# Attention, channel mix and gated convolution: the second stage's weight parts move from GpSimd to VectorE and ScalarE

## The edit

The low parts of w_in are made on VectorE, and three of its hi parts move from VectorE to ScalarE. w_out gets a buffer of its own (`wo_raw`) and is loaded after the last w_r product; its hi parts are made on ScalarE and its low parts on VectorE, one block of 128 columns at a time, each after the w_v products of that block. The split of the first x2 on VectorE moves from slot 2 to slots 5 to 8 of the last half. GpSimd keeps only the two combinations there.

```diff
--- before.py
+++ after.py
@@ -146,6 +146,7 @@
         mix = ExitStack()
         with ExitStack() as late:
             ws_raw = sb("ws_raw", [P, 4, PT, DF // 2], F32, late)
+            wo_raw = sb("wo_raw", [P, FT, DM], F32, late)
         xT = sb("xT", [P, KT, 1 + S], stack=mix)
         diff = sb("diff", [P, KT, HALF], stack=mix)
 
@@ -215,7 +216,7 @@
         w1_hi_act, w1_hi_dve, w_lo_done = sem("w1_hi_act"), sem("w1_hi_dve"), sem("w_lo_done")
         wi_loaded = [sem(f"wi_loaded{i}") for i in range(KT)]
         ws_made, wa2_hi_done, ws_hi_done, wi_lo_done = sem("ws_made"), sem("wa2_hi_done"), sem("ws_hi_done"), sem("wi_lo_done")
-        wo_loaded = [sem(f"wo_loaded{i}") for i in range(FT // (DF // DM))]
+        wo_loaded = sem("wo_loaded")
         wo_hi_done, wo_lo_done = sem("wo_hi_done"), sem("wo_lo_done")
         wv_hi_dve, wv_lo_dve = sem("wv_hi_dve"), sem("wv_lo_dve")
 
@@ -259,8 +260,7 @@
 
         weights1 = (parts(wk_v, wk_raw, wa_hi, wa_lo, 1) + parts(wr_v, wr_raw, wr_hi, wr_lo, per)
                     + parts(wv_v, wv_raw, wb_hi, wb_lo, per))
-        weights_out = parts(wo_v, wv_raw, wb_hi, wb_lo, per)
-        W1, WO = len(weights1), len(weights_out)
+        W1 = len(weights1)
 
         WV_POOL = (FT // per) // 2
         W1_POOL = W1 - WV_POOL
@@ -478,10 +478,10 @@
             load_x2(0)
             store_x2(B - 1, 0)
 
-            sp.wait_ge(tile_done, TILES * NH)
-            for i in range(WO):
-                src, raw_w, _, _ = weights_out[i]
-                sp.dma_start(raw_w, src).then_inc(wo_loaded[i], 16)
+            sp.wait_ge(tile_done, TILES * (NH - 1) + FT + KT)
+            sp.wait_ge(k2_done, FT * NH)
+            for f in range(0, FT, per):
+                sp.dma_start(wo_raw[:, f:f + per], wo_v[:, f:f + per]).then_inc(wo_loaded, 16)
             store_x2(B - 1, 1)
             for b in range(B):
                 if b + 1 < B:
@@ -587,24 +587,8 @@
             for m in range(FT):
                 low_k2(NH - 1, m)
 
-            pool.wait_ge(ws_made, len(SUMS))
-            for i, op in enumerate(LOWS[:3]):
-                pool.wait_ge(wa2_hi_done, i + 1)
-                nc.gpsimd.tensor_tensor(part_of_wi(wi_lo, op), part_of_wi(wi_raw, op), wi_hi[:, op].bitcast(F32),
-                                        ALU.subtract).then_inc(wi_lo_done, 1)
-
-            pool.wait_ge(tile_done, TILES * (NH - 1) + FT + KT)
-            for i, op in enumerate(LOWS[3:]):
-                at = SUMS.index(op)
-                pool.wait_ge(ws_hi_done, i + 1)
-                nc.gpsimd.tensor_tensor(ws_lo[:, at], ws_raw[:, at], wi_hi[:, op].bitcast(F32),
-                                        ALU.subtract).then_inc(wi_lo_done, 1)
             combine(B - 1, 0)
             combine(B - 1, 1)
-            for i in range(WO):
-                _, raw_w, hi, lo = weights_out[i]
-                pool.wait_ge(wo_hi_done, i + 1)
-                nc.gpsimd.tensor_tensor(lo, raw_w, hi.bitcast(F32), ALU.subtract).then_inc(wo_lo_done, 1)
 
         @block.tensor
         def _(pe):
@@ -950,7 +934,7 @@
             for b in range(B):
                 project_in(b)
                 if b == 0:
-                    pe.wait_ge(wo_lo_done, WO)
+                    pe.wait_ge(wo_lo_done, KT)
                 project_out(b)
 
         @block.scalar
@@ -1010,6 +994,13 @@
                 act.wait_ge(w1_loaded[i], 16)
                 nc.scalar.copy(hi, raw_w).then_inc(w1_hi_act, 1)
 
+            def high_w_out(n):
+
+                cols = slice(P * n, P * n + P)
+                act.wait_ge(wo_loaded, 16 * FT // per)
+                act.wait_ge(tile_done, TILES * (NH - 1) + FT + KT + n + 1)
+                nc.scalar.copy(wb_hi[:, :, cols], wo_raw[:, :, cols]).then_inc(wo_hi_done, 1)
+
             act.sem_inc(xk_hi_done, KT)
             act.sem_inc(xr_hi_done, KT)
             load_rows(act, 0, 1, False)
@@ -1053,6 +1044,12 @@
                     if h and slot in (1, 3):
                         high_xr(h, slot - 1)
                         high_xr(h, slot)
+                    if h == NH - 1 and slot == FT + 1:
+                        act.wait_ge(tile_done, TILES * (NH - 1) + FT)
+                        for t in range(KT):
+                            act.wait_ge(wi_loaded[t], 16)
+                        for op in LOWS[:3]:
+                            nc.scalar.copy(wi_hi[:, op], part_of_wi(wi_raw, op)).then_inc(wa2_hi_done, 1)
                     if slot >= 1:
                         mlp(h, slot - 1)
                     if h < NH - 1:
@@ -1064,6 +1061,8 @@
                         high_w1(WR_IN + (0 if slot == 5 else 2))
                     if h == 0 and slot in (9, 10, 11, 12):
                         high_w1(slot - 9)
+                    if h == NH - 1 and slot in (FT + KT + 3, FT + KT + 5, FT + KT + 7):
+                        high_w_out((slot - FT - KT - 3) // 2)
                     if h == NH - 1 and slot in (10, 11, 12, 13):
                         i = slot - 10
                         op = LOWS[3 + i]
@@ -1098,6 +1097,8 @@
                 def first_tap(q):
                     act.wait_ge(h_done, FT * b + q + 1)
                     act.wait_ge(a_done, READS_A * (GROUPS * b + q // 2 + 1))
+                    if b == 0 and q == 0:
+                        act.wait_ge(wo_lo_done, KT)
 
                     wait(act, gf_done, FT * b + max(q + 1 - GRING, 0))
                     m = tile_of(q)
@@ -1125,6 +1126,8 @@
                     nc.scalar.copy(x2_hi[:, x0:x1], x2_raw[:, x0:x1]).then_inc(x2_hi_done, 1)
 
                 copy_first(0)
+                if b == 0:
+                    high_w_out(KT - 1)
                 relu_11(0)
                 relu_12(0)
                 first_tap(0)
@@ -1331,6 +1334,15 @@
                 nc.vector.tensor_tensor(x2_lo[:, x0:x1], x2_raw[:, x0:x1], x2_hi[:, x0:x1].bitcast(F32),
                                         ALU.subtract).then_inc(x2_lo_done, 1)
 
+            def low_w_in(op, raw_w):
+                nc.vector.tensor_tensor(low_of(op), raw_w, wi_hi[:, op].bitcast(F32), ALU.subtract).then_inc(wi_lo_done, 1)
+
+            def low_w_out(n):
+                cols = slice(P * n, P * n + P)
+                dve.wait_ge(wo_hi_done, n + 1)
+                nc.vector.tensor_tensor(wb_lo[:, :, cols], wo_raw[:, :, cols], wb_hi[:, :, cols].bitcast(F32),
+                                        ALU.subtract).then_inc(wo_lo_done, 1)
+
             def sum_w(op, x, y, how):
                 nc.vector.tensor_tensor(ws_raw[:, SUMS.index(op)], x, y, how).then_inc(ws_made, 1)
 
@@ -1430,11 +1442,12 @@
                     if h < NH - 2 and slot in (12, 14, 16, 18):
                         turn(h + 2, h % 2, (slot - 12) // 2)
                     if not ahead:
-                        if slot == 2:
-                            for k, (x0, x1) in enumerate(PIECES):
-                                dve.wait_ge(x2_loaded[k], 16)
-                                nc.vector.tensor_copy(x2_hi[:, x0:x1], x2_raw[:, x0:x1]).then_inc(x2_hi_done, 1)
-                                low_x2(0, k)
+                        if 5 <= slot < 5 + len(PIECES):
+                            k = slot - 5
+                            x0, x1 = PIECES[k]
+                            dve.wait_ge(x2_loaded[k], 16)
+                            nc.vector.tensor_copy(x2_hi[:, x0:x1], x2_raw[:, x0:x1]).then_inc(x2_hi_done, 1)
+                            low_x2(0, k)
                         if slot == FT + 1:
                             a11, a12, a22 = (part_of_wi(wi_raw, op) for op in (A11, A12, A22))
                             a21 = wi_raw[:, 0:PT, DF // 2:DF]
@@ -1448,19 +1461,22 @@
                             sum_w(S2, ws_raw[:, SUMS.index(S1)], a11, ALU.subtract)
                             dve.wait_ge(ws_made, 3)
                             sum_w(S4, a12, ws_raw[:, SUMS.index(S2)], ALU.subtract)
-                        if FT + 2 <= slot < FT + 5:
-                            op = LOWS[slot - FT - 2]
-                            nc.vector.tensor_copy(wi_hi[:, op], part_of_wi(wi_raw, op)).then_inc(wa2_hi_done, 1)
+                        if slot == FT + 2:
+                            for i, op in enumerate(LOWS[:3]):
+                                dve.wait_ge(wa2_hi_done, i + 1)
+                                low_w_in(op, part_of_wi(wi_raw, op))
+                            dve.wait_ge(tile_done, TILES * (NH - 1) + FT + KT)
+                            for i, op in enumerate(LOWS[3:]):
+                                dve.wait_ge(ws_hi_done, i + 1)
+                                low_w_in(op, ws_raw[:, SUMS.index(op)])
+                        if slot in (FT + KT + 5, FT + KT + 7):
+                            low_w_out((slot - FT - KT - 5) // 2)
+            low_w_out(2)
             gate_v(NH - 1, KT - 1)
 
             dve.wait_ge(wi_lo_done, MULTS)
             for n in (0, S + 1):
                 nc.vector.memset(hbuf[:, :, n:n + 1], 0.0).then_inc(pads, 1)
-
```

(10 more changed lines are left out.)

## What the kernel has to compute

```python
# attention, per head: 32-wide local masks (heads 0-3) or stride-32 masks (heads 4-7)
attn = softmax(where(mask, q @ k.T / 8, -1e9)) @ v          # B=4, H=8, S=576, D=64
x = heads side by side                                      # (4, 576, 512)
# channel mix
xk = mu_k * x + (1 - mu_k) * x_prev;  xr = mu_r * x + (1 - mu_r) * x_prev
k = relu(xk @ w_k)                                          # w_k (512, 1024)
x = sigmoid(xr @ w_r) * (k * k @ w_v)                       # w_r (512, 512), w_v (1024, 512)
# gated convolution
h = relu(x @ w_in)                                          # w_in (512, 1024)
gate = sigmoid(conv of h along the sequence, 3 taps per channel)
out = (h * gate) @ w_out                                    # w_out (1024, 512), all float32
```

## The kernel as it stood

| | |
|---|---|
| median of 3 runs | 533.67 us (532.89 to 534.2) |
| profiled execution | 530.84 us, span 529.0 us |
| TensorE matmul busy | 512.2 us, 97% |
| VectorE busy | 379.7 us, 72% |
| ScalarE busy | 307.3 us, 58% |
| GpSimd busy | 163.4 us, 31% |
| mean granted TensorE clock | 0.987 |

### One profiled run, no edit

The page is one execution under the profiler, slowest core; times in us unless marked ns, Lnnn a source line. Parts: engine busy times, 40 slices in busy tenths (PEclk is TensorE's granted clock), DMA queues, the critical chain, the costliest instruction groups (busy, mean ns, idle before and its releaser), DMA issues.

```text
span 529.0 us, 15222 instructions
## 1 busy us (share of the span) xinstructions
PE 512.2 (97%) x6106; PEld 471.8 (89%) x6106; DVE 379.7 (72%) x891; ACT 307.3 (58%) x827; POOL 163.4 (31%) x182
## 2 busy tenths in 40 slices
PE   8899999999999999999999898869999999999997
PEld 6577999999999999999999898858898889889985
DVE  4769996667657576657755972998769927995890
ACT  3489288296394592790971740537457627854752
POOL 8029973261031550132531859740000000000000
PEclk9899999999999999999999999979999999999999
DMA  9973334263242452431308005204204030401002
GB/s 208 239 228 60 70 89 66 74 146 70 78 67 57 109 106 47 92 65 37 114 2 336 27 2 178 94 1 156 81 0 158 1 100 1 156 29 53 1 1 99
DMA packets 102171, 46.24 MB, mean 87 GB/s; under 512 B 91476, under 2 KB 91604, under 8 KB 102100
## 3 DMA queue, kind: packets, MB, share of 16 engines
q1 hardware_dynamic: 97150, 37.62, 27.7%
q0 software_dynamic: 2208, 6.98, 3.7%
q10 hardware_dynamic: 2742, 0.66, 0.8%
HBM read 32.26 MB, written 12.98 MB: 86 GB/s over the span
## 4 chain that ended last, share of the span: by engine, by line
PE 89%; DVE 5%; POOL 3%; issue 1%; ACT 1%; DVEq 0%; ACTq 0%; POOLq 0%
PE ps L930 19%; PE ps L775 9%; PE ps L776 8%; PE ps L777 8%; PE ps L826 6%; PE ps L827 6%; PE ps L828 6%; PE ps L873 5%; PE ps L875 5%; PE ps L876 5%; PE ps L761 5%; PE ps L638 3%; PE ps L700 2%; DVE gf L1506 2%; PE ps L681 2%
## 5 line engine op out<-in xcount | busy, mean ns | idle before, releaser
L552 POOL TENSOR_TENSOR k_lo<-k,k_hi 128x288 fp32r<-128x288 f32 x64 | 60.0, 947 | 118.3 <-ACT k_hi L988 118.2
L873 PE MATMUL ps<-x_hi,wi_hi 128*128 128x288 f32 x224 | 68.0, 304 | 8.3 <-ACT p1s L1079 5.6
L826 PE MATMUL ps<-k_hi,wb_hi 128*128 128x288 f32 x256 | 76.0, 297 | 0.0
L827 PE MATMUL ps<-k_lo,wb_hi 128*128 128x288 f32 x256 | 75.5, 295 | 0.0
L828 PE MATMUL ps<-k_hi,wb_lo 128*128 128x288 f32 x256 | 75.4, 295 | 0.0
L875 PE MATMUL ps<-x_lo,wi_hi 128*128 128x288 f32 x224 | 67.8, 303 | 0.0
L775 PE MATMUL ps<-xk_hi,wa_hi 128*128 128x288 f32 x224 | 67.0, 299 | 0.0
L776 PE MATMUL ps<-xk_lo,wa_hi 128*128 128x288 f32 x224 | 66.1, 295 | 0.0
L777 PE MATMUL ps<-xk_hi,wa_lo 128*128 128x288 f32 x224 | 66.0, 295 | 0.0
L930 PE MATMUL ps<-wb_hi,g_hi 128*128 128x512 f32 x144 | 57.1, 397 | 0.0
L930 PE MATMUL ps<-wb_lo,g_hi 128*128 128x512 f32 x144 | 57.0, 396 | 0.0
(11 more groups left out here) (131 smaller groups left out, 1294.1 us busy)
## 6 DMA issues: line engine op xcount, KB each, us to landing
x_raw<-x2d SPq DMA_DIRECT2D x12, 576.0 KB, 5.9
x2d<-xt POOLq DMA_DIRECT2D x8, 576.0 KB, 3.8
out_dram<-ob SPq DMA_DIRECT2D x16, 256.0 KB, 2.1
raw<-in_q_dram SPq DMA_DIRECT2D x96, 36.0 KB, 2.0
raw<-in_k_dram SPq DMA_DIRECT2D x96, 36.0 KB, 1.9
x2d<-x2s SPq DMA_DIRECT2D x4, 576.0 KB, 3.2
wk_raw<-in_moe_w_k_dram SPq DMA_DIRECT2D x4, 512.0 KB, 7.6
wv_raw<-in_moe_w_v_dram SPq DMA_DIRECT2D x4, 512.0 KB, 5.9
```

The costliest lines, as they stand in the source:

```text
L552: nc.gpsimd.tensor_tensor(k2_lo[:, m], k2[:, m % K2RING], k2_hi[:, m].bitcast(F32), ALU.subtract).then_inc(k2_done, 1)
L826: nc.tensor.matmul(dst, wb_hi[:, f, cols], k2_hi[:, f, :], start=(f == 0), stop=False)
L827: nc.tensor.matmul(dst, wb_hi[:, f, cols], k2_lo[:, f, :], start=False, stop=False)
L873: nc.tensor.matmul(dst, w_hi, x2_hi[:, x, kk], start=(not more and kk == 0), stop=False, skip_group_check=more)
```

## On the chip

The changed kernel took 516.66 us (median of 4 runs, 515.64 to 517.33); the kernel before, with one run more, 533.28 us (532.56 to 534.2). Times and ratios leave out executions in the chip's slower state, more than 1.5% above the fastest of the same kernel, as three of ten were in one experiment. The traced executions stand closer together: 517.33 against 530.84 us, spans 515.5 against 529.0 us, 13.5 us.

A forecast was written before the change was run, and what follows sets the result against it. TensorE was held up through VectorE and ScalarE by GpSimd's low parts. Removing 12.3 us of waits and low clock, plus 1 us short waits, less 1.7 us new waits, gives 11.6 us: 522.0 us, range 518.5 to 526.5.

The forecast's parts named there:

- TensorE's long pause: TensorE's 5.0 us wait for p1s, traced to two VectorE gate products taking 9.71 us while GpSimd made w_out's low parts.
- TensorE's wait for them: Second stage: TensorE waits 1.6 us for ws_lo, the low parts of w_in; the change was to remove it.
- a wait of TensorE for low parts of a w_r operand: Before the second stage: TensorE waits 1.7 us for xr_lo; splitting x behind the xr_lo operations was to end it.
- 5.6 + 1.6 us of waits: TensorE's waits for p1s (5.6 us, 5.0 at once) and for ws_lo (1.6 us), both to be removed.
- 3.4 us of low clock: After the long pause, TensorE's granted clock of 0.58 from 352 to 360 us loses 3.4 us of full-speed work.
- 1 us of short waits: Further short TensorE waits of the same groups, estimated at 1 us more to be gained.
- the eleven VectorE operations: Weight operations added on VectorE, 1.21 us each, 13.3 us; seven fall into idle time beside w_v products, three nearly so.
- 1.7 us of new waits: TensorE waits expected from the added VectorE operations and GpSimd's last combines meeting VectorE's operations, a cost of 1.7 us.
- The forecast way to a slower kernel: All eleven operations precede gates and sums: 13.3 us of TensorE wait, clock loses 3.4 us again, 538 us; slower 0.03.

## Afterwards

### Why the prediction was right in its mechanism and too small in its sum

**The main cause, foreseen.** The prediction said that TensorE's long pause came from two gate products on VectorE (the multiplication of h by its gate) that took 9.71 us because GpSimd was making the low parts of w_out at the same time. It did, and taking them from GpSimd is the main cause of the gain of 16.6 us. With these low parts cut to one element each and all else left in place, the gate products took 1.42 us and the kernel 522.03 against 532.19 us, 10.2 us less; by the traces 9.0 us of this lie in the second stage, between its first product and the first w_out product, and 0.9 us ahead of it, where the edit changes nothing. The Trainium skill (SBUF — State Buffer, section "SBUF: two separate sides") says that a VectorE operation with two SBUF inputs and a GpSimd operation that reads SBUF share a port pair as "an exclusive lock, not a bandwidth split", held for the whole instruction. This case's traces agree that the operation that comes second is held up. In length they go further: with the low parts cut into 32 instructions of 0.44 us, one gate product still lasted 12.97 us, over all of them and not over one.

**The low parts of w_in, right, but not a term of its own.** The prediction booked 1.6 us for TensorE's wait for them. Their move alone, on the kernel before, won nothing (532.59 against 532.19 us), because the w_out low parts then fell on a convolution step ahead of the sums that TensorE waits for, and its longest pause grew from 5.0 to 10.1 us. The change without this part took 525.62 us, with it 516.66: there the w_in low parts on GpSimd and the new w_out low parts on VectorE held each other up, TensorE waited 7.7 us and its clock stood at 0.50 for 10 us. So the move of the w_out parts pays without the move of the w_in parts (together with the later split of x2 6.0 us, 525.62 against 531.63 us), and the move of the w_in parts pays only behind it (8.1 us by the spans of the traces). The sum of single waits could not show that.

**The order of the x2 split, right inside the change only.** The prediction booked 1.7 us for a wait of TensorE for low parts of a w_r operand, which a later split of x2 was to end. The wait is gone, and inside the change the second stage starts 1.8 us earlier, though traces without the later split differ among themselves by as much. Alone, the same move cost 4 us (536.14 against 532.19 us): four low parts of w_in came 1.9 us later, and the w_out low parts hit a convolution step, with a pause of 10.6 us.

**The terms of the stage, mis-sized.** The second stage, from its first product to the first w_out product, took 35.7 us before. Its 168 matmuls start 0.132 us apart at the full clock, 22.2 us in all, so 13.5 us were lost there. For these the prediction had 5.6 + 1.6 us of waits, 3.4 us of low clock and 1 us of short waits, 11.6 us. It counted one fall of the clock, at 352 to 360 us, and missed the other at 341 to 345 us (0.58). From the matmuls, which start 0.24 us apart in 341.6 to 345.0 and in 353.2 to 358.0 us, the two cost 8.2 x 0.108 / 0.24 = 3.7 us, little more than the 3.4 us that were booked, since part of the 8 us that were booked was pause and not slow work. That the two sizes nearly agree is luck. The remaining 13.5 - 3.7 = 9.8 us are pauses of TensorE and what it loses around them. The view of waits lists 8.3 us of them (5.6 + 1.6 + 1.1), the prediction took 8.2. So its 1 us for short waits should have been 2.6 us.

**The added work, right.** The prediction gave the eleven VectorE operations 13.3 us and put 1.7 us of new waits on TensorE. They took 3.49 + 4.62 + 1.22 + 2.35 + 1.22 = 12.9 us, and the changed stage takes 24.3 us, 2.1 us over its 22.2, of which 1.0 us is a wait for the last gate of w_v. The forecast way to a slower kernel, all of them on TensorE's path, did not come: eight had ended when the second stage began.

**The step that failed.** Two sizes of the sum were off, and the second put the time below the range. First, by the traces the change is worth 13.5 us (530.84 against 517.33 us) where 11.6 were forecast, mostly by the short waits above, 1 us booked where the trace leaves 2.6 us. With this put right the forecast would have been 533.67 - 13.5 = 520.2 us, still inside 518.5 to 526.5 us. Second, the prediction took its terms from a traced execution of 530.84 us and subtracted them from a median of 533.67 us, as if all executions lost the same, and put the distance between the two at nothing. That median lay 2.8 us above its traced execution, the changed kernel's 0.7 us below, 3.5 us together: 17.0 us between 533.67 and 516.66 us in place of 13.5. The kernel before spread from 529.86 to 536.29 us over 24 runs, the changed one from 515.64 to 517.33 us over 4. Part of the 3.5 us comes from the few runs behind the first median: against later medians of the kernel before (532.19 us of 24 runs and 531.63 us of 13) the change is worth 15.0 to 15.5 us. What the longer executions of the kernel before lose stays open: a second trace of it, of 530.38 us, showed the same waits as the first, and only the first stage varied, by 1.5 us over four traces with the same instructions up to its end.

### What to carry to other kernels

When a VectorE operation takes many times its usual time in a trace, look at what GpSimd does in the same microseconds. Its price can be the whole run of GpSimd's instructions, and TensorE's slow products behind the pause as well. Where other edits moved such GpSimd work against VectorE's, it only hit another VectorE operation (5.0 us of pause on one, 10 us on another), and cutting it smaller did not help; what helped was to take it off GpSimd. Do not add up parts of such a change that were priced one by one, and let the range hold the distance between the traced execution and the median.

### What the runs showed of the hardware

- A run of GpSimd instructions kept one VectorE operation out for its whole length: a gate product that takes 0.75 us alone took 9.04 us beside four instructions of 2.35 us and 12.97 us beside 32 of 0.44 us, and a convolution step (0.8 us alone) 10.2 and 10.3 us beside four. With low parts of w_in on GpSimd and low parts of w_out on VectorE, VectorE's three operations took 3 us each and GpSimd's four together 12.3 in place of 9.4 us: there they seem to have taken turns. What decides between the two was not tried.
- GpSimd can be the one that waits: in the changed kernel its first combination, which takes 0.8 us elsewhere, took 2.84 us beside two low parts on VectorE that took their usual 2.35 us.
- Not every VectorE operation is held: a sum with one operand in PSUM (`ps`, which TensorE writes) took its usual 0.46 us beside the w_out low parts that began at 341.11 us in the kernel before, and the gate product right behind it was held.

```profile
341.66 0.46 DVE L1478 TENSOR_TENSOR hbuf<-ps,u3s 128x288 f32<-128x288 f32 x1
```

- GpSimd needs 2.35 us for a low part of 128x1024 that VectorE makes in 1.2 us, and cutting it into eight pieces made it 3.3 us (13.27 us for all four).
- A pause of TensorE of 1.1 us at 340.5 us, with TensorE busy 6.93 of the 8 us ahead of 341 us, was followed by products 0.24 us apart in place of 0.132 for 3.4 us: the clock at its lower level of 1.2 GHz without a long pause.
